# Attention with two MLPs: weight loads, row norms and the last pair placed elsewhere in the order

### What is the reference?

```python
# attention, q, k, v: (4, 8, 576, 64), s: (4, 8, 576)
scores = (q @ k^T) / sqrt(64)
cum = cumsum(max(s, 0))
scores = where(causal, -1e9, scores + min(-(cum_i - cum_j), 0))
x = softmax(scores) @ v              # as (2304, 512)
# first MLP, with a root mean square norm of each row
xn = x / sqrt(mean(x * x) + 1e-6) * rms_g
x = (silu(xn @ w_gate) * (xn @ w_val)) @ w_out     # d_ff 1536
# second MLP, without the norm, own weights
out = (silu(x @ w2_gate) * (x @ w2_val)) @ w2_out
```

### What was edited?

- `LW`, one piece that issued four weight loads at place 30, becomes four pieces, one behind the second tile of each of the pairs 4 to 7.
- Block 0 is normalised by halves: half 0 among the second batch's pairs, half 1 among the third's, with the first operand splits behind it (before: splits among the fourth batch's).
- Block 1's square roots and reciprocals leave attention and go into the first phase's loop, with block 2's; their result is put in columns of `x_t` that are free by then.
- The row scalings (`XN`) of the blocks 1 and 2 leave that loop for the first phase's down projection, two per step.
- `P1`, `P5` and `P2` of the first step are put 12, 8 and 5 places ahead of the end of attention's list. The buffers they write are placed first, and PSUM banks are dealt out in another order; `P1` and `P2` no longer wait for all of attention's PSUM reads.

```diff
@@ step_order
-            last = len(BLOCK_HALVES) - 1
-            scale = [("R", last, h, 0) for h in range(2)] + [("RV", last, h, c) for h in range(2) for c in range(RV_PARTS)]
-            scale += [("XN", t, h, c) for t in (1, last) for h, c in HALF_ROWS]
...
             yield "P7", ph, j, 0
+            if ph == 0 and j in (1, 2):
+                for h in range(2):
+                    yield "R", j, h, 0
...
             yield "P3", ph, j, 0
-            if ph == 0 and j:
-                yield from scale[3 * j - 3:3 * j]
+            if ph == 0 and j > 1:
+                for n in range(4 * RV_PARTS * (j - 2) // (FT - 2), 4 * RV_PARTS * (j - 1) // (FT - 2)):
+                    yield "RV", 1 + n // (2 * RV_PARTS), n // RV_PARTS % 2, n % RV_PARTS
@@ phase_order
+        scale = normed_rows(1) + normed_rows(2) if ph == 0 else []
         for f in range(FT - LAST_F):
...
+            yield from scale[2 * f:2 * f + 2]
@@ order
+    RAW_RING, LW_PAIR = 4, 4
+    NORM_APART = 8
+    AHEAD = (("P1", 12), ("P5", 8), ("P2", 5))
     order = list(attention_order())
-    order.insert(30, ("LW", 0, 0, 0))
+    for n in range(RAW_RING):
+        order.insert(order.index(("S", LW_PAIR + n, FULL - 1, 0)) + 1, ("LW", n, 0, 0))
...
-    among(BATCH_PAIRS - 1, 16, 8, scaled((0, 0)))
-    among(2 * BATCH_PAIRS - 1, 16, 8, scaled((0, 1), (1, 0)) + normed_rows(0))
-    among(3 * BATCH_PAIRS - 1, 16, 7, scaled((1, 1)) + first)
-    for t in range(len(BLOCK_HALVES)):
-        for m in range(MLPS):
-            order += phase_order(t * MLPS + m)
+    for h in range(2):
+        among((h + 1) * BATCH_PAIRS - 1, 16, 1, [("R2", 0, h, 0)])
+        rows = [("RV2", 0, h, c) for c in range(RV_PARTS)] + [("XN", 0, h, c) for c in range(KT)]
+        among((h + 1) * BATCH_PAIRS - 1, 22, NORM_APART, rows + (first if h else []))
+    mlp = [x for t in range(len(BLOCK_HALVES)) for m in range(MLPS) for x in phase_order(t * MLPS + m)]
+    for x, behind in AHEAD:
+        mlp.remove((x, 0, 0, 0))
+        order.insert(len(order) - behind, (x, 0, 0, 0))
+    order += mlp
@@ banks, rows
-    a_ring, b_bank, c_ring, spare = (4, 6, 0), 5, (7, 1), (2, 3)
+    a_ring, b_bank, c_ring, spare = (4, 0, 6), 5, (1, 7), (2, 3)
...
+        def rms(t, h):
+            return x_t[:, (t - 1) * 2 + h, 0:W] if t else tok_cols(sq_sum, t, h)
@@ weights of the first down projection, ScalarE
-                    act.wait_ge(xn_done, TOKENS // W * KT)
-                    act.wait_ge(sq_added, PAIRS)
+                    act.wait_ge(ss_ready, rms_no(2, 1))
@@ P1 (ScalarE) and P2 (VectorE)
                     if n:
                         act.wait_ge(gate1_done, n)
-                    else:
-                        act.wait_ge(ring_done, RINGS)
```

More of the change, by code:

```diff
@@ L161, in step_order, with normed_rows @@
             yield "P3", ph, j, 0
-            if ph == 0 and j:
-                yield from scale[3 * j - 3:3 * j]
+            if ph == 0 and j > 1:
+                for n in range(4 * RV_PARTS * (j - 2) // (FT - 2), 4 * RV_PARTS * (j - 1) // (FT - 2)):
+                    yield "RV", 1 + n // (2 * RV_PARTS), n // RV_PARTS % 2, n % RV_PARTS
         yield "E2", ph, FT - 1, 0
+    def normed_rows(t):
+        return [("XN", t, h, c) for h, c in HALF_ROWS]
     def phase_order(ph):
@@ L201, in among @@
             at += apart
[L203 to L207, removed]
-    among(BATCH_PAIRS - 1, 16, 8, scaled((0, 0)))
-    first = [("XW", 0, n, 0) for n in range(8)] + [(x, 0, n, 0) for x, n in (("WA", 0), ("WS", 0), ("WB", 0), ("WA", 1), ("WS", 1))]
-    among(2 * BATCH_PAIRS - 1, 16, 8, scaled((0, 1), (1, 0)) + normed_rows(0))
-    among(3 * BATCH_PAIRS - 1, 16, 7, scaled((1, 1)) + first)
-    for t in range(len(BLOCK_HALVES)):
-        for m in range(MLPS):
-            order += phase_order(t * MLPS + m)
+    first = [("XW", 0, n, 0) for n in range(8)] + [(x, 0, n, 0) for x, n in (("WA", 0), ("WS", 0), ("WB", 0), ("WA", 1), ("WS", 1))]
+    for h in range(2):
[7 more added lines that the diff above has]
+    order += mlp
     S_RINGS = ((4, 5), (0, 1))
@@ L267, in attention_moe_program @@
     raw_use = {x: n for n, x in enumerate(raw_order)}
-    RAW_RING = 4
     raw_places = [n % RAW_RING for n in range(len(raw_order))]
@@ L295, in product_bank, with rms_no @@
         return b_bank if kind == "P2" else c_ring[j % 2] if kind in ("P5", "P3") else a_ring[j % 3]
+    def rms_no(t, h):
+        return (t - 1) * 2 + h + 1
     def rms_bank(h):
@@ L351, in attention_moe_program @@
             wo_sp = [sb(two, f"wo_sp{i}", [P, 2, DM], F32R) for i in range(WO_RING)]
-            th = [sb(two, f"th{i}", [P, W]) for i in range(2)]
-            p1 = sb(two, "p1", [P, W])
+            gate1, p1, th0 = (sb(two, x, [P, W]) for x in ("gate1", "p1", "th0"))
+            u2_0 = sb(two, "u2_0", [P, W])
             u2_gate2_val2 = sb(two, "u2_gate2_val2", [P, 3 * W])
-            u2 = [sb(two, "u2_0", [P, W])[:, :], u2_gate2_val2[:, 0:W]]
+            u2 = [u2_0[:, :], u2_gate2_val2[:, 0:W]]
             gate2, val2 = u2_gate2_val2[:, W:2 * W], u2_gate2_val2[:, 2 * W:3 * W]
@@ L359, in attention_moe_program @@
             u3 = sb(two, "u3", [P, W])
-            gate1 = sb(two, "gate1", [P, W])
+            th = [th0, sb(two, "th1", [P, W])]
             u_sp2 = [sb(two, f"u_sp2_{i}", [P, 2, 2 * W], F32R) for i in range(U_RING)]
@@ L570, in first_use @@
                 if bank in (rms_bank(0), rms_bank(1)):
-                    eng.wait_ge(rms_done, 2)
+                    eng.wait_ge(rms_done, rms_no(2, 1))
             elif bank == BANKS[before][0][2]:
@@ L673, in _ @@
                 elif kind == "LW":
-                    for k in range(RAW_RING):
-                        load_raw(k)
+                    load_raw(a)
                 elif kind == "PV0" and a + 2 < PAIRS:
@@ L895, in _ @@
                     w = W // RV_PARTS
-                    x = tok_cols(sq_sum, a, b)[:, c * w:(c + 1) * w]
+                    x = rms(a, b)[:, c * w:(c + 1) * w]
                     if kind == "RV2":
@@ L899, in _ @@
                     else:
-                        dve.wait_ge(rms_done, b + 1)
+                        dve.wait_ge(rms_done, rms_no(a, b))
                     nc.vector.reciprocal(x, x).then_inc(rinv_done, 1)
                 elif kind == "XN":
-                    if (b, c) == HALF_ROWS[0]:
-                        dve.wait_ge(rinv_done, max(rv_no[a, h, RV_PARTS - 1] for h in range(2)))
+                    if c == 0:
+                        dve.wait_ge(rinv_done, rv_no[a, b, RV_PARTS - 1])
                         dve.wait_ge(g_loaded, 16)
@@ L907, in _ @@
                     x = tok_cols(x_t[:, c, :], a, b)
-                    nc.vector.scalar_tensor_tensor(out=x, in0=x, scalar=g_col[:, c:c + 1], in1=tok_cols(sq_sum, a, b),
+                    nc.vector.scalar_tensor_tensor(out=x, in0=x, scalar=g_col[:, c:c + 1], in1=rms(a, b),
                                                    op0=ALU.mult, op1=ALU.mult).then_inc(xn_done, 1)
@@ L962, in _ @@
                         dve.wait_ge(si1_done, n)
-                    else:
-                        dve.wait_ge(ring_done, RINGS)
                     apart(dve)
@@ L1069, in _ @@
                 elif kind == "R":
-                    act.wait_ge(ss_ready, b + 1)
-                    nc.scalar.activation(tok_cols(sq_sum, a, b), psum[:, rms_bank(b), 0:W], ACT.Sqrt, bias=eps_col[:, :],
+                    act.wait_ge(ss_ready, rms_no(a, b))
+                    act.wait_ge(blocks_done, len(SPLITS[0]))
+                    apart(act)
+                    nc.scalar.activation(rms(a, b), psum[:, rms_bank(b), 0:W], ACT.Sqrt, bias=eps_col[:, :],
                                          scale=1.0 / DM).then_inc(rms_done, 1)
@@ L1275, in _ @@
                     pe.wait_ge(sq_added, PAIRS)
-                    ring_taken(pe, ring_held[rms_bank(b)])
+                    if a == 1:
+                        ring_taken(pe, ring_held[rms_bank(b)])
+                    else:
+                        pe.wait_ge(rms_done, rms_no(1, b))
                     apart(pe)
```

### What does the profiler show before the change?

How to read it: one execution, slowest core, us unless ns; L and a number is a source line. 1 busy time by engine, 2 the same in 40 slices (tenths; PEclk the granted TensorE clock), 3 DMA queues, 4 the chain that set the end, 5 groups by cost and what they waited for, 6 DMA issues and landing times.

```text
span 1102.7 us, 19046 instructions
## 1 busy us (share of the span) xinstructions
PE 1042.4 (95%) x5884; PEld 924.9 (84%) x5884; DVE 777.8 (71%) x1441; ACT 613.1 (56%) x1322; POOL 723.7 (66%) x830
## 2 busy tenths in 40 slices
PE   7699988879989999999999999999999999999998
PEld 3465655547888999997799999999879999999987
DVE  6567668875899457878578754888857776488752
ACT  4477776864645445555356553565545564365633
POOL 3477757688775927869468783687845868358731
PEclk9899989989999999999999999999999999999999
DMA  7655534301212311232312231122241223212111
GB/s 153 175 141 129 139 106 119 97 13 39 78 58 78 96 39 42 75 92 72 124 40 77 77 96 58 39 77 73 82 134 39 76 63 96 73 39 72 64 58 58
DMA packets 153618, 89.71 MB, mean 81 GB/s; under 512 B 62190, under 2 KB 135918, under 8 KB 153518
## 3 DMA queue, kind: packets, MB, share of 16 engines
q1 hardware_dynamic: 148718, 87.30, 27.7%
q10 hardware_dynamic: 4800, 1.18, 0.6%
HBM read 83.67 MB, written 4.79 MB: 80 GB/s over the span
## 4 chain that ended last, share of the span: by engine, by line
PE 61%; DVE 9%; issue 2%; POOL 1%; ACT 1%; DMA 0%; DVEq 0%; ACTq 0%; POOLq 0%
PE psum L1316 41%; PE psum L1193 20%; DVE b_sp L827 1%; DVE x_t L908 1%; DVE u_sp L819 1%; DVE x_t L842 1%; DVE u_raw L1000 1%; DVE a_sp L955 1%; DVE u_gate_val L987 1%; DVE th L997 1%; DVE u_gate_val L977 1%; DMA out<-u_gate_val 0%; DVE u_raw L1007 0%; DVE gate L967 0%; ACT wo_sp L1023 0%
## 5 line engine op out<-in xcount | busy, mean ns | idle before, releaser
L1316 PE MATMUL psum<-b_sp,a_sp 128*128 128x384 f32 x3024 | 533.5, 335 | 10.7 <-DVE u_gate_val L977 5.9
L1316 PEld LDWEIGHTS psum<-b_sp,a_sp 128*128 128x128 f32 x3024 | 522.8, 188 | 20.5 <-DVE u_gate_val L977 9.6
L718 POOL TENSOR_TENSOR wo_sp<-raw,wo_sp 128x512 fp32r<-128x512 f32 x72 | 108.1, 1508 | 100.4 <-ACT wo_sp L1023 100.4
L819 DVE TENSOR_TENSOR u_sp<-u_raw,u_sp 128x768 fp32r<-128x768 f32 x72 | 107.7, 1496 | 78.0 <-ACT u_sp L1031 77.3
L1193 PE MATMUL psum<-wo_sp,u_sp 128*128 128x512 f32 x648 | 149.0, 390 | 4.1 <-DVE u_sp L819 3.4
L1193 PE MATMUL psum<-u_sp,wo_sp 128*128 128x384 f32 x864 | 150.3, 334 | 0.0
L1193 PEld LDWEIGHTS psum<-u_sp,wo_sp 128*128 128x128 f32 x864 | 149.9, 188 | 0.0
L790 POOL TENSOR_TENSOR a_sp<-s,a_sp 128x512 fp32r<-128x512 f32 x72 | 101.2, 1405 | 70.6 <-ACT a_sp L1119 70.6
L1193 PEld LDWEIGHTS psum<-wo_sp,u_sp 128*128 128x128 f32 x648 | 121.2, 188 | 31.1 <-DVE u_sp L819 4.8
L777 POOL TENSOR_TENSOR s<-raw 128x256 f32<-128x256 f32 x72 | 77.0, 1070 | 81.3 <-DVE a_sp L955 81.3
L1067 ACT ACTIVATE probs<-probs,neg_max 128x576 f32<-128x576 f32 (+2 forms) x144 | 82.9, 579 | 41.2 <-DVE neg_max L880 41.0
(11 more groups left out here) (93 smaller groups left out, 1459.8 us busy)
## 6 DMA issues: line engine op xcount, KB each, us to landing
raw<-in_moe_w_gate SPq DMA_DIRECT2D x72, 256.0 KB, 3.0
raw<-in_moe_w_val SPq DMA_DIRECT2D x72, 256.0 KB, 3.4
raw<-in_moe_w_out SPq DMA_DIRECT2D x72, 256.0 KB, 2.9
cum_bc<-cum_scratch SPq DMA_DIRECT2D x16, 512.0 KB, 9.3
out<-u_gate_val SPq DMA_DIRECT2D x18, 256.0 KB, 2.0
cum_tail<-cum_scratch SPq DMA_DIRECT2D x15, 288.0 KB
k_raw<-in_k SPq DMA_DIRECT2D x32, 128.0 KB, 2.9
q_raw<-in_q SPq DMA_DIRECT2D x28, 128.0 KB, 2.7
```

What stands on the lines that cost most here:

```text
L718: nc.gpsimd.tensor_tensor(wo_sp[n % WO_RING][:, LO, :], raw_tiles("wo", n), wo_sp[n % WO_RING][:, HI, :].bitcast(FP32), ALU.subtract).then ...
L819: nc.vector.tensor_tensor(us[:, LO, :], u_raw(ph, f), us[:, HI, :].bitcast(FP32), ALU.subtract).then_inc(u_lo_done, 1)
L1316: mm = nc.tensor.matmul(psum[:, bank, 0:W], a_sp[n % GV_RING][:, w, A_PLACE[a_name], kt, :], b_sp[:, B_PLACE[b_name], x, kt, :], start=fre ...
```

### What were the times without the change?

| what | value |
| --- | --- |
| measured, median of 3 | 1102.88 us (1102.82 to 1103.8) |
| profiled execution, its own time | 1104.51 us |
| its span in the profile | 1102.7 us |
| TensorE matmul busy | 1042.4 us (95%) |
| VectorE busy | 777.8 us (71%) |
| GpSimd busy | 723.7 us (66%) |
| ScalarE busy | 613.1 us (56%) |

### What did the forecast say?

Attention, to about 250 us, was taken as bound by no single engine for long, then TensorE where its inputs come in time. 1102.9 - 8.5 - 6 + 1 - 5 = 1084.4 us; predicted 1084.5 us, range 1077 to 1093 us.

### Did it help?

The edit saved 0.67% of the run time.

The changed kernel takes 1096.58 us (median of 7 runs, 1093.96 to 1100.45) against 1103.8 us for the one before beside it (1102.82 to 1104.2): a ratio of 0.9933, 95% interval 0.992 to 0.9947. It is 7.2 us faster; 18.4 us had been forecast, and the time lies above the range. The profiled execution of the changed kernel took 1096.58 us, with a span of 1094.8 us (before: 1104.51 and 1102.7 us).

The account below looks back on a forecast made before the run.

Parts of the forecast that it names:

- The weight loads: Near the start: spreading four loads over pairs 4 to 7 frees an early transfer attention needs, taking 8.5 us off the end.
- the strongest way to the other side: Spread loads delay gate or row loads 2 to 3 us, four times; TensorE stalls cancel loop gain: 1106 us; slower 0.03.
- Attention's end: At 240 to 250 us: three products fill TensorE's gaps; square roots, reciprocals and splitting leave late pairs: 5 us together.
- The loop of the first MLP: Gate and value loop: VectorE holds up TensorE; moving scalings out gives 6 us back, less 1 us for ScalarE's square roots.
- the down projection would hide the 16 scalings: First MLP: row scalings of about 0.92 us each leave the loop for the down projection, where TensorE was expected to hide them.
- the forecast's 8.8 us: VectorE in the first MLP's loop: 14.8 us less from 16 scalings, 6.0 us more from 8 reciprocals.
- the forecast's three terms of 8.5, 5 and 5 us: Weight loads near the start 8.5 us; attention's end 5 us; first MLP's loop 6 us less 1 us for square roots.

### Why was the prediction wrong?

The direction was right and the size was not. The kernel became 7.2 us faster (1103.8 to 1096.6 us) where 18.4 us had been forecast. The forecast read each removed wait or piece of work as time off the end. The main cause of the small gain is that what was freed was filled again or was never the limit: the moved weight loads delayed later transfers (8.5 us forecast, 5.0 us kept up to the start of pair 11, counted from 0 to 15), the rest of attention stayed as long as GpSimd's work made it (1.4 us of 5), and the way from the loop through the down projection paid 4.3 of the 5.4 us that the loop had gained.

**The weight loads: mechanism right, price wrong.** The forecast took 8.5 us for them. The stall near the start went as said, and pair 6 starts 7.9 us earlier. The step that failed is that the loads were put at nothing in their new place. The four loads of 0.5 MB stand beside the row loads and gate loads of the pairs 4 to 7. With the loads spread in this way alone the kernel took 1101.67 us against 1103.4 us, ratio 0.9982: less than 2 us kept. Its profiled execution was 7.1 us early at pair 6 and 3.7 us at pair 11, and lost 2 us more in the first MLP's loop, where its granted clock was 0.96 and not 1.00. With the same loads in the pairs 9 to 12 it took 1097.38 us against 1102.66 us, ratio 0.9948, and the pairs 7 to 9 were back at 11.8, 12.1 and 12.6 us from 12.4, 13.6 and 15.3. The forecast named such a delay, 2 to 3 us four times, as the strongest way to the other side and left it out of the sum. The rows of the issue queue show how it goes; in the changed kernel (start, duration, in us):

```profile
94.46 0.54 SPq L650 DMA_DIRECT2D cum_tail<-cum_scratch  x1
95.04 0.46 SPq L645 DMA_DIRECT2D cum_bc<-cum_scratch  x1
95.55 0.47 SPq L661 DMA_DIRECT2D raw<-in_moe_w_gate  x1
96.06 2.55 SPq L661 DMA_DIRECT2D raw<-in_moe_w_val  x1
98.65 4.58 SPq L637 DMA_DIRECT2D q_raw<-in_q  x2
```

The weight load and the row load behind it hold the queue for 2.55 and 4.58 us, where a row load of this kind (x2) took 0.92 us in the same pairs of the kernel before. The Trainium skill ("DMA: Bandwidth & Descriptors", Queues, rings and completion order) says that each DMA engine takes the descriptors of one issuing engine's ring in ring order; the rows agree in that the transfers issued behind the weights come late (from 98 to 135 us the gate tail's mask waited 6.3 us for its transfer, in the kernel before 1.4 us). No run here issued the weights from another engine.

**Attention's end: the wrong engine was named.** The step that failed is that work taken from VectorE and ScalarE, and products put into TensorE's gaps, would shorten this stretch. The forecast took 5 us off attention's end, because square roots, reciprocals and splits (ScalarE and VectorE) leave the last pairs and three products fill TensorE's gaps. Between pair 11 and the loop's second gate VectorE's work fell from 72.3 to 63.4 us (busy time), and the stretch only from 100.6 to 99.2 us. GpSimd was busy 77.0 and 75.1 us. With its squares of the attention output cut short, 12.5 us of GpSimd's work less, the stretch fell by 9.1 us to 90.1 us and the kernel to 1085.85 us (before: 1102.66 us), and VectorE's waits for GpSimd's masks fell from 10.6 to 1.6 us. Moving the first block's splits and weight preparations about in this stretch changed it by 2.2 us at most. The three products ahead gave nothing: without them the kernel took 1095.42 us. The forecast read a low busy share and a low clock of TensorE in one window of 10 us (240 to 250 us) as room for work. In the same row GpSimd is busy 9.46 of 10 us, which the forecast passed over.

**The loop of the first MLP: right for the loop, wrong for what follows.** The forecast gave 6 us back, as VectorE held up TensorE there, and 1 us away for two more square roots. The loop from second to last gate went from 83.1 to 77.7 us, so 5.4 us for a net 5 us, and of TensorE's idle 7.4 us in it 2.3 us are left. That the size fits so well is in part luck: VectorE's busy time fell by 5.9 us there (77.0 to 71.1 us), not by the forecast's 8.8 us. The step that failed is the next one, that the down projection would hide the 16 scalings: from the last gate to the next phase the changed kernel takes 59.8 us, 4.3 us more than before. Of these, 2.3 us lie in the down projection. Without the scalings its matmuls took 51.2 us and not 52.2 us, so 1.0 us is shown to be theirs. In both kernels the granted clock was 0.50 for some 3 us of it. The changed kernel with its three early products put back behind attention has the scalings and a clock of 1.00, and took 52.3 us against 50.0 us in the kernel before; there the scalings are the likely cause of all 2.3 us, which no run shows alone. The other 2 us lie ahead of the down projection: two reciprocals (1.36 us) of the last step but one stand on VectorE behind the last gate and ahead of the work that TensorE's last product waits for, and it waits 1.8 us. This is read from the rows; no run moved them. VectorE was busy 10 us of 10 from 360 to 380 us in the changed kernel (length, then busy time of TensorE's matmuls, its weight loads, VectorE, ScalarE and GpSimd, granted clock, DMA share, GB/s):

```profile
360.00:370.00 10.00, 10.00 (x60) 10.00 (x59) 10.00 (x9) 5.24 (x9) 9.66 (x8) 1.00 0.33 105
370.00:380.00 10.00, 9.35 (x54) 9.03 (x53) 10.00 (x8) 3.59 (x6) 7.36 (x5) 1.00 0.36 107
```

The same scaling took 0.92 us (median) in the kernel before and 1.09 us in the down projection; the longest was 1.65 us. What GpSimd does beside it matters. Two scalings of the changed kernel, the first (from 362.08 us) beside a busy GpSimd and the second (from 380.16 us) beside an idle one, took 1.647 and 0.605 us. The windows over them, columns as above:

```profile
362.08:363.72 1.64, 1.64 (x12) 1.64 (x11) 1.64 (x3) 0.00 (x0) 1.64 (x2) 1.00 0.79 231
380.16:380.76 0.60, 0.60 (x6) 0.60 (x5) 0.60 (x3) 0.00 (x0) 0.00 (x0) 1.00 0.82 224
```

The Trainium skill ("SBUF — State Buffer", section SBUF: two separate sides) says that a VectorE operation with two inputs in SBUF and a GpSimd operation that reads SBUF take turns on one pair of ports, each for its whole instruction. The trace agrees: the same shape takes 0.605 us with no GpSimd instruction beside it and up to 1.648 us beside its instructions.

What added up: against the forecast's three terms of 8.5, 5 and 5 us, the traces show 5.0 us up to pair 11, 1.4 us from there to the loop, and 1.1 us for loop and down projection together, 7.5 us in all.

### What carries over to other kernels?

Price a moved piece twice: what its old place gives back, and what its new place pays, in the rows of the engine and the queue that it lands on. Before time is taken off a stretch for one engine's lighter load, see which engine the others wait for there (here the waits of VectorE for GpSimd's masks), since 8.9 us less of VectorE went with 1.4 us and 12.5 us less of GpSimd with 9.1 us. Where an engine walks one list in order, look at where side work comes to stand in a stage's last step: here 1.36 us of it, placed at the end of the step before, was followed by a wait of TensorE of 1.8 us.

### What did the runs show of the hardware?

The granted clock of TensorE fell to its lower level (0.50, which is 1.2 of 2.4 GHz) inside attention, behind stretches in which it was little busy. In the changed kernel it was busy 1.20 of 4 us from 184 us, and the clock then was down from about 188 to 199 us; it was busy 2.36 of 4 us from 204 us, and the clock fell again at about 209 us. Windows of the changed kernel (length, then busy time of TensorE's matmuls, its weight loads, VectorE, ScalarE and GpSimd, granted clock, DMA share, GB/s):

```profile
184.00:188.00 4.00, 1.20 (x13) 0.71 (x9) 3.35 (x8) 2.19 (x5) 2.95 (x8) 1.00 0.44 150
188.00:192.00 4.00, 3.22 (x13) 1.90 (x14) 3.97 (x11) 1.97 (x9) 1.83 (x5) 0.57 0.10 39
192.00:196.00 4.00, 4.00 (x21) 2.62 (x22) 3.94 (x16) 2.40 (x7) 3.64 (x7) 0.50 0.46 105
196.00:200.00 4.00, 4.00 (x17) 2.97 (x17) 1.52 (x5) 2.12 (x7) 3.67 (x6) 0.65 0.52 116
200.00:204.00 4.00, 4.00 (x28) 2.07 (x26) 1.67 (x7) 3.76 (x11) 3.80 (x7) 1.00 0.01 4
204.00:208.00 4.00, 2.36 (x22) 1.40 (x16) 3.45 (x8) 1.68 (x5) 4.00 (x7) 1.00 0.00 0
208.00:212.00 4.00, 1.28 (x5) 0.79 (x5) 2.10 (x8) 0.86 (x3) 3.67 (x6) 0.63 0.72 212
```

TensorE reads as busy 4.00 of 4 us both from 192 us and from 200 us, but with 21 matmuls at the lower level and 28 at the upper (of mixed shapes): a busy share alone doesn't show the clock. Over pair 11 to the second gate the mean granted clock was 0.93 before and 0.86 in the changed kernel, so the changed kernel spent about 28 us of that stretch at the lower level (2 x 0.14 x 99.2) and the one before about 14 us. How much of the stretch's length this is by itself stays open: no run held the clock and changed nothing else. That it is little is suggested by two pairs of kernels. With the three products behind attention the mean was 0.90 and the stretch took 99.3 us, against 0.86 and 99.2 us in the changed kernel. The kernel before with its weight loads in the pairs 9 to 12 had 0.87 and 102.6 us, against 0.93 and 100.6 us.

The clock's last fall doesn't follow from TensorE's wait alone. In the changed kernel it waited 1.79 us until 344.67 us, and the clock was at 0.50 from 345.6 us:

```profile
338.50:345.60 7.10, 5.31 (x29) 4.56 (x28) 6.33 (x11) 2.76 (x5) 3.47 (x3) 1.00 0.38 107
345.60:349.00 3.40, 3.40 (x13) 3.40 (x12) 2.95 (x6) 1.99 (x4) 0.76 (x1) 0.50 0.31 94
```

Without the three products ahead, and also with the squares cut short, TensorE waited 1.8 us at the same place and the clock stayed at 1.00. What makes the difference no run shows.
